# Windowed attention on half tiles of the matrix engine: plain fp32 queries and keys kept resident, weights packed two triangles to a tile

## The chip, the cores and the metric

The kernel runs on one core of one Trainium2 chip. The core has a matrix engine (TensorE, PE in the profile, with its weight loads as PEld), a vector engine (VectorE, DVE), a scalar engine (ScalarE, ACT), GpSimd (POOL) and SyncE (SP), which issues all the transfers here. The metric is device time in microseconds (us), lower is better; the time before is the median of three runs.

## The reference

Three blocks run one behind the other: attention, a token mixing block, and a Fourier mixing block with a two-layer perceptron. The change is in the attention alone, with 2 batches, 8 heads, 768 positions, head size 64:

```python
scores = scale * np.matmul(q, k.transpose(0, 1, 3, 2))
is_sink = pos[None, :] < n_sink                      # 4 sinks
in_window = (rel >= 0) & (rel < window)              # rel = query - key, window 128
scores = np.where(is_sink | in_window, scores, -1e9)
a = softmax(scores)                                  # row sum + 1e-9 in the divisor
attn_out = np.matmul(a, v)
```

With tiles of 128 positions a query tile sees its own key tile (the lower triangle of it), the key tile before it (the upper triangle of it), and the four sinks.

## The kernel before, in words

The work of attention is cut into 48 units: a unit is one tile of 128 queries (j = 0 to 5) of one pair of heads (a = 0, 1) of one batch. Two units are a duo (24 of them), six units a pair of heads (8 of them). Each engine runs through an order written out by hand, a step `st` for each unit; the engines meet by semaphores.

For a unit, in order:

- `score` (PE): for each head two products with 260 key columns. The query operand `q_st` stacks a rounded half and a remainder on its 128 rows, and the keys exist as `k_hi2` and `k_lo2`, each twice over on the 128 rows. ACT rounds queries and keys (`round_qk`), DVE makes the remainder of the queries (`q_rest`), POOL that of the keys (`k_rest`), pair by pair into two slots, and SP loads a pair only when the pair two before it is used up.
- `mask_max` (DVE, L762): adds the mask, writes `e_sb`, and gets the row's extreme, one instruction for each head.
- `exps` (ACT, L586): the exponential, with its row sum.
- `invert` (DVE, L771 and L773), once for a duo: row sum + 1e-9, reciprocal.
- `normalise_duo` (POOL, L499 and L505), once for a duo: multiplies `e_sb` by the reciprocal into `p_sb`, and the sinks' columns into `ps_sb`.
- `turn` (PE, L1056 and L1053): transposes the weights of a unit, 128x128 at a time, into one of the two banks 4 and 5.
- `copy_turned` and `copy_sinks` (DVE L781 and L788, or ACT L596): move them to `pt_sb` and `sk_sb`.
- `weigh` (PE): four products in plain fp32 with the values (two for j = 0), each over all 128 output rows with zeros beside the head's values, and from j = 2 on one more for the sinks of a whole duo's rows (16 rows). A product in plain fp32 is two passes in the profile.
- `round_x` (ACT, L600) and `rest_x` (DVE, L792), once for a duo: the result as a rounded half and a remainder, out of bank 6 or 7.

PE takes, at each step, `score(st)`, `weigh(st - 7)`, `turn(st - 5)`. All matrix products share the helper line L1020. After the last `weigh` ACT goes on to round the token weights (L283) and to the sine; `angles(0)` is the first product of the next block, and `reduce(0)` its range reduction on DVE.

Of the kernel before, what the change touches and what calls it, by code (L numbers as in the profile page):

```python
# [28 lines left out]
ALU = mybir.AluOpType  # L29
# [28 lines left out]
def build(nc, qT, kT, v, v_sinks, w_theta, w_tok, w_ch, dft_d, dft_s, w12, eye, out, n_sink, window):  # L58
# [16 lines left out]
    with ctx:  # L75
# [27 lines left out]
        rowsum = at("rowsum", small + 384, [P, UNITS * 2])  # L103
# [29 lines left out]
        PR, ER, TR = 4, 8, 4  # L133
# [8 lines left out]
        q_in = next_at("q_in", [P, 2, 2, S])  # L142
        k_in = next_at("k_in", [P, 2, 2, NS * KT])
        q_st = next_at("q_st", [P, 2, 2, S], F32R)
        k_hi2 = next_at("k_hi2", [P, 2, 2, NS * KT], F32R)
        k_lo2 = next_at("k_lo2", [P, 2, 2, NS * KT], F32R)
        pt_sb = next_at("pt_sb", [P, TR, 2, 2 * P])
# [5 lines left out]
        p_sb = next_at("p_sb", [P, PR, 2, KT + P])  # L153
        mask = next_at("mask", [P, 3, KT + P])
        v_sink = next_at("v_sink", [P, 2, B, NPAIR, P])
        ps_sb = next_at("ps_sb", [P, 2, P])
        sk_sb = next_at("sk_sb", [P, 2, P])
# [52 lines left out]
        bank = [ctx.enter_context(nc.psum_tensor(f"bank{i}", [P, 512], F32)) for i in range(8)]  # L210
# [4 lines left out]
        eye_in, sink_in, idle_zero = sem("eye_in"), sem("sink_in"), sem("idle_zero")  # L215
        eye_rounded, mask_zero, mask_made = sem("eye_rounded"), sem("mask_zero"), sem("mask_made")
        qk_in = [[sem(f"qk_in{i}_{sl}") for sl in range(2)] for i in range(6)]
        v_in = [sem(f"v_in{i}") for i in range(2)]
        qk_hi, k_lo, q_lo = sem("qk_hi"), sem("k_lo"), sem("q_lo")
        scores, masked, exped = sem("scores"), sem("masked"), sem("exped")  # L220
        sum_eps, inverted, normed = sem("sum_eps"), sem("inverted"), sem("normed")
        turned, pt_even, pt_odd, sk_copied = sem("turned"), sem("pt_even"), sem("pt_odd"), sem("sk_copied")
        pv, xhi_done, xlo_done = sem("pv"), sem("xhi_done"), sem("xlo_done")
# [94 lines left out]
        LAG_TURN, LAG_PV = 5, 7  # L318
        LAG_EXP, LAG_ROUND_X = 1, 7
        LAG_NORM = 2  # L320
        LAG_COPY = {"act": 6, "dve": 5}
        LAG_INVERT, LAG_REST_X = 1, 7
        LAG_SINKS = 5

        QK_STEP = {"act": 1, "dve": 2, "pool": 2}
        WARM_UP = 14

        def copier(u):

            return "dve" if u % 2 or u % NS == 2 else "act"  # L330

        def qk_pieces(n):

            cuts = (0, NH, NS) if n else (0, 1, NH, NS)
            return [(kq, t0, t1) for t0, t1 in zip(cuts, cuts[1:]) for kq in "kq"]

        def qk_piece(n, i):
            kq, t0, t1 = qk_pieces(n)[i]
            w = KT if kq == "k" else P
            return kq, slice(t0 * w, t1 * w)  # L340

        def qk_count(n, j):

            before = sum(len(qk_pieces(m)) for m in range(n)) // 2
            return before + 1 + [t0 <= j < t1 for kq, t0, t1 in qk_pieces(n) if kq == "k"].index(True)

        def qk_before(n):
            return sum(len(qk_pieces(m)) for m in range(n))

        def next_pieces(st, engine):  # L350


            n, i = divmod(st - QK_STEP[engine], NS)
            if not (0 <= n < PAIRS - 1 and i < 4) or (engine, i % 2) in (("pool", 1), ("dve", 0)):
                return []
            return [(n + 1, i)]

        def sink_bank(u):

            return bank[6 + u // 2 % 2][0:4 * n_sk, 2 * P:3 * P]  # L360
# [14 lines left out]
        def sinks_before(u):  # L375

            return u // NS * (NS // 2 - 1) + u % NS // 2 - 1

# [35 lines left out]
        def _(sp):  # L416
# [7 lines left out]
            def load_pair(n):  # L424
                b, p, sl = n // NPAIR, n % NPAIR, n % 2
                if n >= 2:
                    for sem_ in (k_lo, q_lo):
                        sp.wait_ge(sem_, qk_count(n - 2, NS - 1))
                for i in range(len(qk_pieces(n))):
                    kq, part = qk_piece(n, i)  # L430
                    src = (kT if kq == "k" else qT)[b, p]
                    sp.dma_start((k_in if kq == "k" else q_in)[:, sl, :, part], src[:, :, part]).then_inc(qk_in[i][sl], 16)  # L432
                if n == 0:
                    sp.dma_start(eye_f[:], eye).then_inc(eye_in, 16)
                sp.dma_start(v_sb[b][:, p], v[b, p]).then_inc(v_in[sl], 16)

            load_pair(0)
            if n_sink:
                sp.dma_start(v_sink[0:4 * n_sk], v_sinks).then_inc(sink_in, 16)
# [16 lines left out]
        def _(pool):  # L456
            nc.gpsimd.memset(mask[:], 0.0).then_inc(mask_zero, 1)
            pool.wait_ge(mask_zero, 1)
            steps = 1

# [12 lines left out]
            for view, value in ((mask[:, 0, 0:n_sink], 0.0), (mask[:, 1, 0:n_sink], 0.0),  # L473
                                (mask[:, 1, P:KT], MASKED), (mask[:, 2, P + n_sink:KT], MASKED)):
                if view.shape[1]:
                    nc.gpsimd.memset(view, value).then_inc(mask_zero, 1)
                    steps += 1
            pool.wait_ge(mask_zero, steps)
            nc.gpsimd.memset(rowinv[:], 0.0).then_inc(mask_made, 1)
            pool.wait_ge(mask_made, 1)  # L480
            def k_rest(n, i):
                sl = n % 2
                _, part = qk_piece(n, i)
                pool.wait_ge(qk_hi, qk_before(n) + i + 1)
                if n >= 2:
                    pool.wait_ge(scores, NS * (n - 1))
                nc.gpsimd.tensor_tensor(k_lo2[:, sl, :, part], k_in[:, sl, :, part],
                                        k_hi2[:, sl, :, part].bitcast(F32), ALU.subtract).then_inc(k_lo, 1)

            def normalise_duo(d):  # L490
                j = 2 * (d % (NS // 2))
                slot, e_slot = 2 * d % PR, 2 * d % ER
                pool.wait_ge(inverted, d + 1)
                if 2 * d >= PR:
                    pool.wait_ge(turned, 2 * d - PR + 2)
                inv = rowinv[:, 4 * d:4 * d + 4].rearrange("p (u a) -> p u a", u=2)
                for first_u, n_u, W in ((0, 1, P), (1, 1, KT + P)) if j == 0 else ((0, 2, KT + P),):
                    us = slice(first_u, first_u + n_u)
                    last = nc.gpsimd.tensor_tensor(  # L499
                        p_sb[:, slot:slot + 2][:, us, :, 0:W].rearrange("p u a w -> p (u a) w"),  # L500
                        e_sb[:, e_slot:e_slot + 2][:, us, :, 0:W].rearrange("p u a w -> p (u a) w"),
                        inv[:, us].rearrange("p u a -> p (u a)").unsqueeze(2).broadcast_to([P, 2 * n_u, W]), ALU.mult)
                if j and n_sink:

                    last = nc.gpsimd.tensor_tensor(  # L505
                        ps_sb[:, d % 2, 0:4 * n_sk].rearrange("p (u s) -> p u s", u=4),
                        e_sb[:, e_slot:e_slot + 2, :, P:KT].rearrange("p u a w -> p (u a) w"),
                        inv.rearrange("p u a -> p (u a)").unsqueeze(2).broadcast_to([P, 4, n_sk]), ALU.mult)
                last.then_inc(normed, 1)

            for i in (0, 2, 4):
                k_rest(0, i)
            for st in range(UNITS + LAG_NORM):
                for n, i in next_pieces(st, "pool"):
                    k_rest(n, i)
                if st >= LAG_NORM and (st - LAG_NORM) % 2:
                    normalise_duo((st - LAG_NORM) // 2)

            def whole_x(t):
                b, s = t // NS, t % NS  # L520
                if t == 0:
                    pool.wait_ge(xlo_done, DUOS // 2)
                elif t == 1:
                    pool.wait_ge(xlo_done, DUOS)
                    pool.wait_ge(pv, UNITS)
                elif t > 2:
                    pool.wait_ge(theta_mm, t - 1)
# [3 lines left out]

            whole_x(0)
# [38 lines left out]
        def _(act):  # L571
            def round_qk(n, i):
                sl = n % 2
                kq, part = qk_piece(n, i)
                act.wait_ge(qk_in[i][sl], 16 * (n // 2 + 1))
                if n >= 2:
                    act.wait_ge(scores, NS * (n - 1))
                raw, hi = (k_in, k_hi2) if kq == "k" else (q_in, q_st)
                nc.scalar.copy(hi[:, sl, :, part], raw[:, sl, :, part]).then_inc(qk_hi, 1)

            def exps(u):
                _, _, j = unit(u)
                act.wait_ge(masked, u + 1)
# [6 lines left out]
            def copy_turned(u):  # L590
                _, _, j = unit(u)
                act.wait_ge(turned, u + 1)
                if u >= TR:
                    act.wait_ge(pv, u - TR + 1)
# [763 lines left out]
```

## Time and profile before

| | |
|---|---|
| time before, three runs | 644.70, 646.48, 647.68 us; median 646.48 |
| the profiled execution | 644.78 us, span 643.0 us |
| mean granted clock of TensorE | 0.986 |
| busy in the span | PE 615.3, DVE 326.4, ACT 224.6, POOL 206.5 us |
| stretch of the attention | from 7.2 us (first score product) to 131.2 us (last weighing product) |

The span runs from the first to the last instruction, and the profiled execution took 1.8 us around it. Busy times are summed over groups of instructions that may overlap, and the ends of PE's instructions are modelled, so the distance between two starts tells more of PE than a duration.

### The profile page before, as it was taken

Reading aid. Unit: us, or ns where it says so; the run is one execution under the profiler, and the core shown is the slowest. Engines: PE = TensorE matmul, PEld = TensorE weight load, DVE = VectorE, ACT = ScalarE, POOL = GpSimd, SP = SyncE. Lnnn points to the kernel's source line nnn. Section 1 sums busy time; section 2 is a strip of 40 time slices with the busy share of each in tenths; the row PEclk is TensorE's granted clock in tenths of the full one; section 3 lists DMA queues with packets and bytes.
Section 4 is the critical chain, followed back from the end, with each engine's and each line's share of the span. In section 5 each row is a group of like instructions: output and inputs, shape, how many; then the busy total and the mean of one; then the engine's idle time right before and its main releaser. Section 6 shows DMA issues by size and latency. Waiting matters only on the chain.

```text
span 643.0 us, 8839 instructions
## 1 busy us (share of the span) xinstructions
PE 615.3 (96%) x3414; PEld 531.2 (83%) x3414; DVE 326.4 (51%) x657; ACT 224.6 (35%) x483; POOL 206.5 (32%) x155
## 2 busy tenths in 40 slices
PE   5889999969999999999899999999999999999998
PEld 4778888858888888899899988888888888888886
DVE  3999998477765744449878951113211122211112
ACT  5877887254432422232423533332110112111110
POOL 5878786354334333206320545440000000000000
PEclk9699999999999999999999999999999999999999
DMA  8944460012110000204100243320100000100001
GB/s 268 350 143 138 144 229 1 1 50 99 50 65 1 1 0 1 83 1 131 34 1 2 67 129 101 99 65 1 65 1 0 1 2 0 66 1 1 0 1 65
DMA packets 16666, 39.50 MB, mean 61 GB/s; under 512 B 1376, under 2 KB 10208, under 8 KB 16608
## 3 DMA queue, kind: packets, MB, share of 16 engines
q1 hardware_dynamic: 16624, 38.93, 17.9%
q8 instruction: 27, 0.44, 0.3%
q14 instruction: 15, 0.12, 0.1%
HBM read 35.78 MB, written 3.15 MB: 61 GB/s over the span
## 4 chain that ended last, share of the span: by engine, by line
PE 80%; DVE 11%; issue 3%; ACT 2%; DMA 2%; POOL 1%; SPq 1%; DVEq 0%; POOLq 0%
PE bank L1020 74%; PE bank L1056 3%; DVE x L805 2%; DMA k_in<-kT 1%; DVE x L801 1%; PE bank L1099 1%; DVE fold_lo L885 1%; DVE e_sb L762 1%; DVE wth_lo L303 1%; SPq L432 1%; DVE bn L924 1%; PE bank L1053 1%; PE bank L1171 1%; DVE x_lo L792 1%; DVE x_lo L878 1%
## 5 line engine op out<-in xcount | busy, mean ns | idle before, releaser
L1003 DVE SCALAR_TENSOR_TENSOR h_lo<-bank,h_hi 128x512 fp32r<-128x512 f32 x48 | 33.2, 691 | 199.8 <-ACT h_hi L730 199.8
L730 ACT ACTIVATE h_hi<-bank 128x512 fp32r<-128x512 f32 x48 | 28.7, 598 | 212.4 <-PE bank L1020 212.4
L1020 PE MATMUL bank<-w_hi,h_hi 128*128 128x512 f32 x192 | 75.7, 394 | 0.0
L1020 PE MATMUL bank<-un_hi,w_hi 128*128 128x512 f32 x192 | 75.2, 392 | 0.5 <-DVE un_lo L955 0.5
L1020 PE MATMUL bank<-un_lo,w_hi 128*128 128x512 f32 x192 | 75.0, 390 | 0.0
L1020 PE MATMUL bank<-w_lo,h_hi 128*128 128x512 f32 x192 | 74.9, 390 | 0.0
L1020 PE MATMUL bank<-un_hi,w_lo 128*128 128x512 f32 x192 | 74.8, 390 | 0.0
L1020 PE MATMUL bank<-w_hi,h_lo 128*128 128x512 f32 x192 | 74.8, 390 | 0.0
L297 POOL TENSOR_TENSOR w_lo<-stage_mlp,w_hi 128x512 fp32r<-128x512 f32 x32 | 41.2, 1308 | 61.1 <-ACT w_hi L283 61.1
L586 ACT ACTIVATE e_sb<-e_sb,negmax 128x260 f32<-128x260 f32 (+1 forms) x96 | 46.6, 487 | 17.0 <-DVE negmax L762 17.0
L499 POOL TENSOR_TENSOR p_sb<-e_sb,rowinv 128x1040 f32<-128x1040 f32 (+2 forms) x32 | 43.7, 1376 | 22.9 <-PE bank L1056 11.9
L1020 PE MATMUL bank<-tok_hi,z_hi 128*128 128x512 f32 x192 | 50.7, 345 | 0.0
L1020 PE MATMUL bank<-pt_sb,v_sb 128*128 128x128 f32 x352 | 48.7, 280 | 1.3 <-DVE sk_sb L788 1.1
L1020 PE MATMUL bank<-tok_lo,z_hi 128*128 128x512 f32 x192 | 49.6, 340 | 0.0
L1020 PE MATMUL bank<-tok_hi,z_lo 128*128 128x512 f32 x192 | 49.3, 338 | 0.0
L1020 PEld LDWEIGHTS bank<-pt_sb,v_sb 128*128 128x128 f32 x352 | 44.4, 196 | 1.9 <-issue 1.8
L1020 PEld LDWEIGHTS bank<-un_hi,w_hi 128*128 128x128 f32 x192 | 36.0, 188 | 8.3 <-issue 0.7
L1020 PEld LDWEIGHTS bank<-un_hi,w_lo 128*128 128x128 f32 x192 | 36.1, 188 | 7.9
L1020 PEld LDWEIGHTS bank<-w_hi,h_lo 128*128 128x128 f32 x192 | 36.0, 188 | 7.8
L1020 PEld LDWEIGHTS bank<-un_lo,w_hi 128*128 128x128 f32 x192 | 36.0, 188 | 7.6
L1020 PEld LDWEIGHTS bank<-w_hi,h_hi 128*128 128x128 f32 x192 | 36.1, 188 | 7.5
L1020 PEld LDWEIGHTS bank<-w_lo,h_hi 128*128 128x128 f32 x192 | 36.1, 188 | 7.3
(130 smaller groups left out, 1312.0 us busy)
## 6 DMA issues: line engine op xcount, KB each, us to landing
stage_mlp<-w SPq DMA_DIRECT2D x16, 512.0 KB, 3.3
k_in<-kT SPq DMA_DIRECT2D x15, 396.0 KB, 5.9
q_in<-qT SPq DMA_DIRECT2D x15, 384.0 KB, 6.3
v_sb<-v SPq DMA_DIRECT2D x8, 576.0 KB, 7.5
stage<-w_tok SPq DMA_DIRECT2D x6, 768.0 KB, 4.1
out<-u SPq DMA_DIRECT2D x12, 256.0 KB, 2.1
stage<-dft_s SPq DMA_DIRECT2D x3, 768.0 KB, 4.3
stage<-w_theta SPq DMA_DIRECT2D x2, 512.0 KB, 10.0
```

The costliest lines, as they stand in the source:

```text
L297: last = nc.gpsimd.tensor_tensor(lo, src, hi.bitcast(F32), ALU.subtract)
L303: last = nc.vector.tensor_tensor(lo, src, hi.bitcast(F32), ALU.subtract)
L432: sp.dma_start((k_in if kq == "k" else q_in)[:, sl, :, part], src[:, :, part]).then_inc(qk_in[i][sl], 16)
L499: last = nc.gpsimd.tensor_tensor(p_sb[:, slot:slot + 2][:, us, :, 0:W].rearrange("p u a w -> p (u a) w"), e_sb[:, e_slot:e_slot + 2][:, us ...
L586: last = nc.scalar.activation(e, e, ACT.Exp, bias=negmax[:, 2 * u + a:2 * u + a + 1], scale=-1.0, accum_out=rowsum[:, 2 * u + a:2 * u + a ...
L730: nc.scalar.activation(h_hi[:, g % 3], bank[UP_BANK[g % 3]][:], ACT.Relu).then_inc(hhi_done, 1)
L762: last = nc.vector.tensor_tensor_reduce(out=e_sb[:, u % ER, a, 0:W], in0=bank[2 * (u % 2) + a][:, 0:W], in1=mask[:, min(j, 2), 0:W], scale ...
L792: nc.vector.tensor_tensor(duo_x(x_lo, d), bank[6 + d % 2][:, 0:2 * P], duo_x(x_hi, d).bitcast(F32), ALU.subtract).then_inc(xlo_done, 1)
L805: nc.vector.tensor_tensor(y, y, x_lo[b][:, m, cols].bitcast(F32), ALU.add).then_inc(x2_done, 1)
L1003: nc.vector.scalar_tensor_tensor(out=h_lo[:, g % 3], in0=bank[UP_BANK[g % 3]][:], scalar=0.0, in1=h_hi[:, g % 3].bitcast(F32), op0=ALU.max ...
L1020: return pe.matmul(o, lhsT, rhs, start=start, stop=stop, skip_group_check=True)
L1056: last = pe.transpose(bank[4 + u % 2][:, (2 * i + a) * P:(2 * i + a + 1) * P], p_sb[:, u % PR, a, i * KT:i * KT + P], eye_f[:])
```

## The change

The rounded and remainder copies of queries and keys are gone, and with them `round_qk`, `q_rest` and `k_rest`: the scores are made in plain fp32 from `q_in` and `k_in`, head 0 on rows 0 to 63 and head 1 on rows 64 to 127, one product (two passes) for each head. All 8 pairs have places of their own, so SP's loads wait for no slot, and only the half of the doubled rows that is used is loaded. The two triangles of a query row (own key tile and key tile before) are added into one tile of 128 columns (POOL, a first instruction in `normalise_duo`), so that a duo has four tiles and one of sinks. `turn` is done once for a duo, with ten transposes of 64 rows, the lower half into bank 4, the upper into bank 5. `unpack` (DVE) reads both banks twice, times a mask for the own triangle and times a mask for the other, into `pt_own` and `pt_prev`; ACT copies no turned weights any more. `weigh` makes, for each unit, own, previous and sink parts, each as two products with 64 output rows (head 0 to rows 0 to 63 of the bank, head 1 to rows 64 to 127). The order by units becomes an order by slots `sl` of one duo.

```diff
-        LAG_TURN, LAG_PV = 5, 7
...
-        WARM_UP = 14
+        LAG_TURN, LAG_PV = 3, 4
+        WARM_UP = 7
+        FIRST = 2
...
             def load_pair(n):
...
+                    for a in range(2):
+                        rows = slice(a * DH, (a + 1) * DH)
+                        sp.dma_start(k_in[rows, n, t0 * KT:t1 * KT],
+                                     kT[b, p][rows, a, t0 * KT:t1 * KT]).then_inc(done, 16)
+                        sp.dma_start(q_in[rows, n, t0 * P:t1 * P],
+                                     qT[b, p][rows, a, t0 * P:t1 * P]).then_inc(done, 16)
...
             def normalise_duo(d):
...
+                pool.wait_ge(exped, 2 * d + 2)
+                e_late = e[:, first_u:2]
+                nc.gpsimd.tensor_tensor(<e_late own columns>, <same>, <e_late second tile's columns>, ALU.add)
                 pool.wait_ge(inverted, d + 1)
...
             def invert(d):
-                nc.vector.tensor_scalar_add(rowsum[:, cols], rowsum[:, cols], 1e-9).then_inc(sum_eps, 1)
+                nc.vector.tensor_reduce(out=rowinv[:, cols], in_=rowsum[:, cols], axis=mybir.AxisListType.X,
+                                        op=ALU.add).then_inc(sum_eps, 1)
...
+            def unpack(d):
+                dve.wait_ge(turned, d + 1)
+                nc.vector.tensor_tensor(pt_own[:, d % PTR, :, 0:n], rows, own_mask[:, kind, :, 0:n], ALU.mult)
+                nc.vector.tensor_tensor(pt_prev[:, d % PTR, :, first_t:4], rows[:, :, first_t:4],
+                                        <prev_mask, broadcast>, ALU.mult).then_inc(unpacked, 1)
...
         # VectorE
+            for sl in range(DUOS + LAG_PV + 1):
+                mask_max(2 * sl)
+                unpack(sl - LAG_TURN)
+                invert(sl - 1)
+                if sl in (5, 6):
+                    split_lo(dve, first["theta"] + sl - 5)
+                rest_x(sl - LAG_PV - 1)
+                mask_max(2 * sl + 1)
+                if sl == DUOS + LAG_PV:
+                    reduce(0)
...
         # ScalarE
+            for sl in range(DUOS + LAG_PV + 1):
+                exps(2 * sl - 1)
+                exps(2 * sl)
...
+                round_x(sl - LAG_PV - 1)
...
         # TensorE
             def score(u):
+                    rows = slice(a * DH, (a + 1) * DH)
+                    last = mm(bank[2 * (u % 2) + a][:, 0:W], q_in[rows, n, j * P:(j + 1) * P],
+                              k_in[rows, n, k0:k0 + W], start=True, stop=True)
...
+            def turn(d):
+                if d:
+                    pe.wait_ge(unpacked, d)
...
+                    for h in range(2):
+                        rows = slice(h * HP, (h + 1) * HP)
+                        last = pe.transpose(bank[4 + h][:, i * HP:(i + 1) * HP], tile[rows], eye_f[rows, rows])
...
+            def weigh(d):
+                pe.wait_ge(unpacked, d + 1)
+                if d >= 2:
+                    pe.wait_ge(xlo_done, d - 1)
...
+                    for i, part in enumerate(parts):
+                        for a in range(2):
+                            o = bank[6 + d % 2][a * DH:(a + 1) * DH, u * P:(u + 1) * P]
+                            last = mm(o, *part(a), start=(i == 0), stop=(i == len(parts) - 1))
...
+            for sl in range(DUOS + LAG_PV):
+                weigh(sl - LAG_PV)
+                score(2 * sl)
+                turn(sl - LAG_TURN)
+                score(2 * sl + 1)
+                if sl == DUOS + LAG_TURN - 1:
+                    angles(0)
```

Each call stands under a bound on `sl` that is left out above; operands in angle brackets are shortened.

## Rows read from the trace of the kernel before

**Rows 1.** The page: busy time of the engines over the span.

```profile
PE 615.3 (96%) x3414; PEld 531.2 (83%) x3414; DVE 326.4 (51%) x657; ACT 224.6 (35%) x483; POOL 206.5 (32%) x155
```

**Rows 2.** Windows: start:end, width, busy by engine, PEclk, DMA share, GB/s.

```profile
20.00:30.00 10.00, 9.57 (x50) 8.89 (x51) 9.83 (x31) 7.81 (x24) 8.52 (x8) 0.62 0.96 321
60.00:70.00 10.00, 9.72 (x79) 8.84 (x77) 9.12 (x34) 8.00 (x27) 8.33 (x6) 1.00 0.40 124
```

**Rows 3.** The chain that ended last: start, length, what.

```profile
41.61 0.27 PE bank L1053
...
106.74 0.27 PE bank L1053
```

**Rows 4.** Groups by line and form, 0 to 150 us: busy, mean ns | idle before.

```profile
L586 ACT ACTIVATE e_sb<-e_sb,negmax 128x260 f32<-128x260 f32 x80 | 40.3, 505 | 14.7 <-DVE negmax L762 14.7
L487 POOL TENSOR_TENSOR k_lo<-k_in,k_hi 128x792 fp32r<-128x792 f32 x15 | 33.5, 2230 | 5.4 <-ACT k_hi L579 5.4
L499 POOL TENSOR_TENSOR p_sb<-e_sb,rowinv 128x1040 f32<-128x1040 f32 x16 | 30.7, 1920 | 19.0 <-PE bank L1056 11.9 <-DVE rowinv L773 7.1
L752 DVE TENSOR_TENSOR q_st<-q_in,q_st 64x768 fp32r<-64x768 f32 x15 | 17.9, 1192 | 1.2 <-ACT q_st L579 0.8
L771 DVE TENSOR_SCALAR rowsum<-rowsum 128x4 f32<-128x4 f32 x24 | 12.2, 507 | 4.1 <-ACT e_sb L586 4.1
L499 POOL TENSOR_TENSOR p_sb<-e_sb,rowinv 128x520 f32<-128x520 f32 x8 | 8.4, 1054 | 0.0
L303 DVE TENSOR_TENSOR wth_lo<-stage,wth_hi 128x1024 fp32r<-128x1024 f32 x2 | 4.0, 2009 | 0.1
```

**Rows 5.** Timeline, PE around one unit: start, length, line, operation.

```profile
72.68 0.28 PE L1020 MATMUL bank<-k_hi,q_st 128*128 128x260 f32 x1
72.80 0.28 PE L1020 MATMUL bank<-k_lo,q_st 128*128 128x260 f32 x1
72.92 1.05 PE L1020 MATMUL bank<-pt_sb,v_sb 128*128 128x128 f32 x8
73.90 0.48 PE L1020 MATMUL bank<-sk_sb,v_sink 16*128 16x128 f32 x2
74.32 0.66 PE L1056 MATMUL bank<-eye_f,p_sb 128*128 128x128 f32 x4
74.73 0.36 PE L1020 MATMUL bank<-k_hi,q_st 128*128 128x260 f32 x1
```

**Rows 6.** Timeline, DVE in two duos.

```profile
75.28 0.68 DVE L781 COPY pt_sb<-bank 128x512 f32<-128x512 f32 x1
75.87 0.41 DVE L792 TENSOR_TENSOR x_lo<-bank,x_hi 128x256 fp32r<-128x256 f32 x1
76.20 0.42 DVE L762 CUSTOM_DVE_ANT_0 e_sb<-bank,mask 128x260 f32<-128x260 f32 x1
76.55 0.42 DVE L762 CUSTOM_DVE_ANT_0 e_sb<-bank,mask 128x260 f32<-128x260 f32 x1
...
108.98 0.15 DVE L771 TENSOR_SCALAR rowsum<-rowsum 128x4 f32<-128x4 f32 x1
109.17 0.18 DVE L773 RECIPROCAL rowinv<-rowsum 128x4 f32<-128x4 f32 x1
109.28 0.69 DVE L781 COPY pt_sb<-bank 128x512 f32<-128x512 f32 x1
```

**Rows 7.** Timeline, the second load and the instruction that waited for it.

```profile
1.44 0.59 SPq L432 DMA_DIRECT2D q_in<-qT  x1
...
4.55 0.41 ACT L579 CAST q_st<-q_in 128x256 fp32r<-128x256 f32 x1 [0.73 <-DMA q_in<-qT]
```

**Rows 8.** Timeline, the end of the attention and what follows.

```profile
130.72 0.48 PE L1020 MATMUL bank<-sk_sb,v_sink 16*128 16x128 f32 x2
...
134.30 0.64 ACT L642 ACTIVATE sin_half<-theta 128x512 f32<-128x512 f32 x1
```

**Rows 9.** Timeline, PE after an idle stretch; the idle time is in brackets.

```profile
17.59 0.56 PE L1020 MATMUL bank<-k_hi,q_st 128*128 128x260 f32 x1 [4.08 <-DVE negmax L762]
```

More of the change, by code:

```diff
@@ L208, in build @@
             w2_lo.append(at(f"w2_lo{f}", w2_place(f) + WT // 2, [P, D], F32R))
-        bank = [ctx.enter_context(nc.psum_tensor(f"bank{i}", [P, 512], F32)) for i in range(8)]
+        banks = ctx.enter_context(nc.psum_tensor("banks", [P, 8, 512], F32))
+        bank = [banks[:, i] for i in range(8)]
         def sem(name):
@@ L481, in k_rest @@
[L481 to L488, printed above, removed]
+                edges = {0: [(mask[:, 0, 0:n_sink], 0.0)],
+                         1: [(mask[:, 1, 0:n_sink], MASKED), (mask[:, 1, P + n_sink:KT], MASKED)],
+                         2: [(mask[:, 2, P + n_sink:KT], MASKED)]}[var]
@@ new lines, in _ @@
+                for view, value in edges:
+                    if view.shape[1]:
+                        nc.gpsimd.memset(view, value).then_inc(mask_zero, 1)
+                        steps += 1
+                pool.wait_ge(mask_zero, steps)
+                nc.gpsimd.memset(rowinv[:], 0.0).then_inc(mask_made, 1)
+            nc.gpsimd.memset(ps_sb[:], 0.0).then_inc(mask_zero, 1)
+            nc.gpsimd.memset(own_mask[:], 1.0).then_inc(mask_zero, 1)
+            nc.gpsimd.memset(prev_mask[:], 1.0).then_inc(mask_zero, 1)
@@ new lines, in _ @@
+            steps += 3
+            pool.wait_ge(mask_zero, steps)
+            for view, n in ((own_mask[:, 0, :, 2:4], 2), (own_mask[:, 1, :, 0:4], 4)):
+                nc.gpsimd.affine_select(out=view, in_=view, compare_op=ALU.is_ge, fill=0.0, base=0,
+                                        pattern=[[HP, 2], [0, n], [1, HP]],
+                                        channel_multiplier=-1).then_inc(parts_made, 1)
+            nc.gpsimd.affine_select(out=prev_mask[:], in_=prev_mask[:], compare_op=ALU.is_ge, fill=0.0, base=-1,
+                                    pattern=[[-HP, 2], [-1, HP]], channel_multiplier=1).then_inc(parts_made, 1)
@@ L503, in normalise_duo @@
[L503 to L517, printed above, removed]
+                first_u = 0 if j else 1
@@ L530, in whole_x @@
                                         x_lo[b][:, :, cols].bitcast(F32), ALU.add).then_inc(xf_made, 1)
+            for d in range(DUOS):
+                normalise_duo(d)
             whole_x(0)
@@ L1041, in score @@
                 last.then_inc(scores, 1)
-            def turn(u):
-                _, _, j = unit(u)
-                if u == 0:
+            def turn(d):
+                if d == 0:
                     pe.wait_ge(eye_in, 16)
-                pe.wait_ge(normed, u // 2 + 1)
-                if u >= 2:
-                    pe.wait_ge(pt_odd if u % 2 else pt_even, u // 2)
-                if u >= 4:
-                    pe.wait_ge(xlo_done, u // 2 - 1)
-                if j >= 2 and u % 2 == 0 and n_sink:
-                    pe.transpose(sink_bank(u), ps_sb[:, u // 2 % 2, 0:4 * n_sk], eye_f[:])
-                for i in range(len(keytiles(j))):
-                    for a in range(2):
-                        last = pe.transpose(bank[4 + u % 2][:, (2 * i + a) * P:(2 * i + a + 1) * P],
-                                            p_sb[:, u % PR, a, i * KT:i * KT + P], eye_f[:])
-                last.then_inc(turned, 1)
@@ L1060, in weigh @@
-            def weigh(u):
-                b, p, j = unit(u)
-                n = u // NS
-                pe.wait_ge(v_in[n % 2], 16 * (n // 2 + 1))
-                if u == 0 and n_sink:
-                    pe.wait_ge(sink_in, 16)
-                pe.wait_ge(pt_odd if u % 2 else pt_even, u // 2 + 1)
-                if j >= 2 and n_sink:
-                    pe.wait_ge(sk_copied, sinks_before(u) + 1)
-                o = bank[6 + u // 2 % 2][:, u % 2 * P:(u % 2 + 1) * P]
-                kts = keytiles(j)
-                sinks = j >= 2 and n_sink
-                for i, kt in enumerate(kts):
-                    for a in range(2):
-                        last = mm(o, v_sb[b][:, p, kt, a * DH:a * DH + P], pt_sb[:, u % TR, i, a * P:(a + 1) * P],
-                                  start=(i == 0 and a == 0), stop=(not sinks and i == len(kts) - 1 and a == 1))
-                if sinks:
-                    last = mm(o, v_sink[0:4 * n_sk, u % 2, b, p], sk_sb[0:4 * n_sk, u // 2 % 2], stop=True)
+                pe.wait_ge(normed, d + 1)
@@ new lines, in turn @@
+                if d:
+                    pe.wait_ge(unpacked, d)
+                tiles = [p_sb[:, d % PR, i // 2, i % 2] for i in range(4)]
+                if n_sink:
+                    tiles.append(ps_sb[:, d % PR])
+                for i, tile in enumerate(tiles):
+                    for h in range(2):
+                        rows = slice(h * HP, (h + 1) * HP)
+                        last = pe.transpose(bank[4 + h][:, i * HP:(i + 1) * HP], tile[rows], eye_f[rows, rows])
+                last.then_inc(turned, 1)
```

274 lines of the change are left out of this document (104 added, 170 removed).

## The prediction, made before the changed kernel was run

> **What bounds the kernel now.** The page comes first: PE is busy for 96% of the span and no other engine for more than 51% [rows 1]. That is a mean over unlike stages, so the windows come next. Inside the attention PE and DVE are both full, 9.72 and 9.12 of 10 us, with ACT and POOL at eight tenths [rows 2]. The chain of waits decides between them: from about 40 us on it runs along PE alone, and its pattern repeats with the pair of heads. The same transpose of the sinks stands in it at 41.61 and at 106.74 us, five pairs apart, so a pair takes 65.13 / 5 = 13.03 us, and a duo 4.34 us [rows 3]. The order of before lets PE work five to seven units behind, so no engine waits long for another.
>
> The prices of PE are read from distances between starts. A pass of 260 columns with rounded operands takes 0.12 us, a plain fp32 product of 128 columns takes two passes in 0.98 / 4 = 0.245 us (0.1225 each), and a 128x128 transpose takes 0.41 / 4 = 0.10 us [rows 5].
>
> **The change, part by part.**
>
> *Work off ACT, POOL and DVE.* The rounding on ACT, the key remainders on POOL (33.5 us) and the query remainders on DVE (17.9 us) go away [rows 4]. The 0.5 us for a row sum that 4 elements need (0.15 us at best, rows 6) shows DVE waiting for POOL's long instructions; POOL's are now shorter. A duo then needs 4 x 0.5 + 0.3 = 2.3 us of ACT, and of POOL two instructions of 512 columns at 1.05 us and a small one, 2.3 us [rows 4]. Both are under the duo's 4.34 us, so I count them as nothing; they are hidden behind DVE and PE, and would cost only if a duo fell below 2.3 us.
>
> *DVE per duo.* From distances in [rows 6]: 512 columns out of PSUM take 0.59 us, 256 take 0.33 us, so 128 more columns cost 0.13 us. `mask_max` is two of 0.35 us for a unit. `unpack` reads 640 and then 512 columns: 0.72 + 0.59 = 1.31 us. `invert` is 0.30 us, `rest_x` 0.41 us to its end. Four masks, `unpack`, `invert` and `rest_x` are 3.4 us, less than 4.34 us. Were DVE alone the bound, the attention would be 20 us shorter.
>
> *But the order makes a ring.* `weigh(d)` waits for `unpack(d)`, and also for `rest_x(d - 2)`, because bank 6 or 7 must be free. Both stand in the DVE slot just before PE's slot of `weigh(d)`. Behind `weigh(d)` in PE's queue stands `score(2 sl)`, and the next DVE slot begins with the mask of that score. So in each slot DVE's mask, `unpack`, `invert`, `rest_x` and PE's `weigh`, `score` follow one another; only the second mask, the transposes and the second score run beside them. Before, no such ring was that short. DVE's part is 0.70 + 1.31 + 0.30 + 0.41 = 2.72 us.
>
> *PE's part of the ring.* A full duo weighs 12 products of 128 columns, 24 passes. No row shows two products on different halves of the array, so this is bounded: one after the other, 24 x 0.1225 = 2.94 us; side by side, where one head's second pass overlaps the other's first, 13 x 0.1225 = 1.59 us. A score pass in plain fp32 has 260 / 128 x 0.1225 = 0.24 us; with the 0.16 us that the row's 0.28 us lies over its distance, a unit's score takes 3 x 0.24 + 0.16 = 0.88 us side by side, 1.12 us in sequence. I take side by side: the two heads share neither rows of the array (score) nor columns (weigh), and a pair of halves is the work of one whole pass of [rows 5].
>
> The Trainium skill, TensorEngine Tiling (Array Packing), section Key Properties, says that different tiles can run in parallel; by it the weighing is 1.6 us as taken, and no row here can show it.
>
> *Changing the shape of the tile.* The sinks' product has 16 rows where its neighbours have 128, and takes 74.32 - 73.90 = 0.42 us instead of 0.245 [rows 5]: two changes cost 0.17 us, one 0.09. The new order changes twice in a slot, once inside the ring: 0.09 us.
>
> The same page and section say that changing the tiling mode drains TensorE; the 0.17 us agree with it.
>
> *Transposes.* Ten for a duo, 64 rows by 128 columns. At 0.10 us each they take 1.0 us in sequence, 0.5 us side by side. In the ring they matter only if they end later than the mask that runs beside them (0.70 us): zero to 0.4 us a slot. I take zero, with the halves side by side as above.
>
> *The ring's sum.* 2.72 + 1.59 + 0.09 + 0.88 = 5.28 us for a full duo. In a pair the first duo saves: mask of 128 columns 0.28, `unpack` 0.26, four products fewer 0.49, its score 0.37, together 1.40. A pair: 3 x 5.28 - 1.40 = 14.4 us, 1.4 more than before's 13.03.
>
> *Beginning.* The scores need no rounding any more. The second load ended its issue at 2.03 us and was there at 4.55 [rows 7]; the fourth issue ends at about 3.3 us, so the first score starts at some 5.8 us instead of 7.2. Slots 0 to 3 have no weighing; each is a chain of score, two masks, exponentials and `invert`, about 3 us. Slot 4 begins at 15.5 to 20 us; PE had fallen to its lower clock there before, after 4.08 us without work [rows 2, 9], and little work may do the same. I take 18.5. The resident loads wait for nothing and arrive earlier than needed; I count them as hidden.
>
> *Sum to the last weighing.* Twenty slots from 4 to 23: 20 x 5.28 = 105.6; less 6 x (0.28 + 0.26 + 0.49) and 6 x 0.37 for the first duos (8.4), less 1.4 at both ends (no `rest_x` in slot 4, no score after 23), and 3 us more for the two remainders of theta's weights, about 2 us each [rows 4], of which a part fills gaps: 98.8 us. Then three slots without scores, each transposes 0.9, `unpack` 1.3, `rest_x` 0.4, `weigh` 1.6, and `angles(0)` with 3.2 us ahead of the last `weigh`: 13.5 us. The last weighing ends at 18.5 + 98.8 + 13.5 = 130.8 us; before it was 130.72 + 0.42 = 131.1 us [rows 8].
>
> *Behind it.* `reduce(0)` now stands behind `rest_x(23)`: 0.4 for the rounding, 0.4 for the remainder, four instructions of 512 columns at 0.59 us, 3.2 to 3.6 us until the sine, which before began 134.30 - 131.14 = 3.2 us after the last weighing [rows 8]: 0.3 us more. The rest of the kernel is untouched.
>
> The sum is 130.8 - 131.1 + 0.3 = 0: 644.8 us against the profiled execution's own 644.78. That execution lies 1.7 us under the median, so the runs should centre between 644.8 and 646.5; I say 646.
>
> **The rivals.** All of them turn on the ring, which multiplies an error of 0.16 us by 20.
>
> *The halves do not overlap.* Then the ring is 2.72 + 2.94 + 0.09 + 1.12 = 6.9 us and the transposes add 0.4: 20 x 2.0, less 3 for the first duos, plus 5 at the end, +42 us, 688 us. For it: no row shows an overlap. Against it: the halves share no part of the array.
>
> *They overlap in part*: rows but not columns (weigh 1.35 us longer, 20 x 1.35 + 4 - 3 = +28 us, 674 us), or only the transposes in sequence (20 x 0.4 + 1 = +9 us, 655 us). The first form decides for slower from 0.16 us a slot on, so it is the likeliest way to a slower kernel.
>
> *The ring is shorter.* A weight load of 64 columns is half of one that now stands before each pass; if a pass needs just its columns at the rate of the 260-column pass (0.12 us for 260, so 0.118 for 128 columns twice, perhaps 0.11), the weighing loses 0.15 us and the score 0.05; 20 x 0.2 = 4 us, and a start at the higher clock takes 3 more: 638 us. For it: PE's starts in [rows 5] lie 15 ns a pass over that rate.
>
> *The clock falls.* PE would idle for about 1.8 us in each slot. At 1.2 GHz instead of 2.4 the weighing and the score add 2.3 us a slot, +46 us, 691 us. Against it: the fall in the rows came after 4.08 us of idleness, with PE 9.57 of 10 us busy as it recovered at 0.62 [rows 2, 9].
>
> *DVE alone is the bound.* If the ring were not there, DVE with its 3.4 us a duo would be last: 24 x 0.9 us less than now, some 625 us. For it: all emptying of PSUM is now on DVE, [rows 6] price it, and ACT has half of each slot free. Against it: the waits of `weigh` as they are written.
>
> The Trainium skill, TensorEngine Tiling (Array Packing), section PSUM Bottleneck, says that tiling speeds TensorE but not the emptying of PSUM; by that rule this rival is what one would expect.
>
> **Chances.** Overlap with the ring at 5.1 to 5.5 us, the forecast: 0.50 (its own range 639 to 652; of it faster 0.14, same 0.24, slower 0.12). Shorter ring 0.13 and DVE alone 0.02, faster. Overlap in part 0.20, no overlap 0.12, the clock 0.03, all slower. Half a per cent, 3.2 us, is about what a measurement here can tell from no change. So faster 0.29, same 0.24, slower 0.47. The range runs from 634 (the shorter ring with some more of the start) to 676 us (rows overlap, columns do not) and leaves out no overlap, the clock, and a little below.
>
> **What would show it.** Right: DVE idle once a slot, 1.5 us or so, released by a score of PE; PE idle once a slot, released by `rest_x`; distances of about 5.3 us between two `unpack`s of full duos; a full weighing of 24 passes in about 1.6 us. Wrong: a weighing near 2.9 us (no overlap), `unpack` waiting for the transposes, the granted clock under 1.00 beyond 30 us, or slots near 3.5 to 4.5 us, which would mean that the ring is not there.

## The result, and the profile after

The changed kernel takes 668.37 us (median of four runs, 661.63 to 671.16) against 646.35 us (four runs, 644.70 to 647.68): a ratio of 1.033, with a 95% interval of 1.029 to 1.037. It is slower by 3.3%. The forecast, 646 us and so no change, was wrong. That the time lies inside the stated range of 634 to 676 us is luck: its upper end stood for halves that overlap in rows but not in columns, and the clock, which decided, was left out of it. The profiled execution took 669.16 us, 24.4 more than that of before, with a mean granted clock of 0.941 where before had 0.986.

The page of the changed kernel: busy time, and the granted clock in 40 slices of 16.7 us.

```profile
PE 599.8 (90%) x3551; PEld 507.1 (76%) x3551; DVE 305.3 (46%) x642; ACT 195.7 (29%) x433; POOL 179.0 (27%) x169
...
PEclk7867777768999999999999999999999999999999
```

Against [rows 1] every engine is busy for less time, and the kernel is slower. The second line says where to look: the clock stays at six to eight tenths over the first nine slices, which are the attention. The windows, with the columns of [rows 2]:

```profile
10.00:20.00 10.00, 4.55 (x28) 2.69 (x30) 4.44 (x24) 5.15 (x21) 4.86 (x6) 0.50 1.03 268
...
60.00:70.00 10.00, 7.58 (x70) 6.35 (x72) 4.22 (x18) 3.55 (x13) 4.84 (x6) 0.69 0.11 46
```

From 10 to 20 us the clock is at half. From 60 to 70 us PE was full at 1.00 before [rows 2]; now it has 7.58 of 10 us, at a clock of 0.69, and DVE has fallen from 9.12 to 4.22. The chain (start, length, what) shows the ring that the prediction described, one weighing with its score after each `rest_x`:

```profile
9.25 7.88 DMA q_in<-qT
...
17.17 0.82 PE banks L959 x4
...
23.09 0.43 DVE e_sb L703
...
25.36 2.19 PE banks L959 x28
...
77.43 3.82 PE banks L959 x28
...
84.13 3.43 PE banks L959 x28
...
89.91 1.76 PE banks L959 x20
...
94.55 3.81 PE banks L959 x28
```

At 25.36 us weighing and score take 2.19 us, at 77.43 us the same 28 passes take 3.82. A pair is 94.55 - 77.43 = 17.12 us; 14.4 was predicted, and before it was 13.03 [rows 3]. PE's timeline inside that pair, the idle time before an instruction in brackets:

```profile
25.36 0.44 PE L959 MATMUL banks<-pt_own,v_sb 128*64 128x128 f32 x4 [1.52 <-DVE pt_prev L732]
...
26.82 0.71 PE L959 MATMUL banks<-k_in,q_in 64*128 64x260 f32 x4
...
84.13 0.54 PE L959 MATMUL banks<-pt_own,v_sb 128*64 128x128 f32 x4 [2.11 <-DVE x_lo L738]
...
86.73 0.80 PE L959 MATMUL banks<-k_in,q_in 64*128 64x128 f32 x4
...
89.91 0.66 PE L959 MATMUL banks<-pt_own,v_sb 128*64 128x128 f32 x8 [1.44 <-DVE x_lo L738]
...
90.94 0.71 PE L959 MATMUL banks<-k_in,q_in 64*128 64x260 f32 x4
...
138.16 0.69 PE L995 MATMUL banks<-eye_f,p_sb 64*128 64x64 f32 x8
```

A full weighing of 24 passes takes 26.82 - 25.36 = 1.46 us at the full clock (1.59 predicted: the halves do run side by side) and 86.73 - 84.13 = 2.60 us at 84 us. Windows of 1 us over the same gaps tell why:

```profile
83.00:84.00 1.00, 0.00 (x0) 0.00 (x0) 0.96 (x5) 0.44 (x3) 0.25 (x2) 1.00 0.00 0
84.00:85.00 1.00, 0.87 (x10) 0.90 (x12) 0.67 (x4) 0.29 (x1) 0.96 (x1) 0.67 0.00 0
85.00:86.00 1.00, 1.00 (x14) 1.00 (x12) 0.00 (x0) 0.81 (x4) 0.12 (x1) 0.50 0.00 0
...
87.00:88.00 1.00, 1.00 (x16) 1.00 (x18) 0.42 (x3) 0.00 (x0) 0.15 (x1) 0.63 0.00 0
...
89.00:90.00 1.00, 0.09 (x2) 0.12 (x4) 0.97 (x5) 0.26 (x1) 0.47 (x2) 1.00 0.00 0
90.00:91.00 1.00, 1.00 (x18) 0.83 (x18) 0.45 (x4) 0.51 (x2) 0.75 (x1) 1.00 0.00 0
```

PE stands still for 2.11 us ahead of 84.13 us. The granted clock is still 1.00 in the gap; it falls to 0.50, which is 1.2 GHz, just after the weighing begins, and returns to 2.4 GHz in the window from 87 us, when that slot's work is nearly done. After the shorter gap from 88.5 to 89.91 it does not fall. This repeats: between 60 and 136 us all ten gaps of 2.10 to 2.11 us are followed by 0.50, and all four of 1.44 to 1.48 us by 1.00.

The Trainium skill, TensorE: Matmul & The Clock Gate, section "HAM oscillation — how this bites in real kernels", describes such a kernel: bursts of products shorter than the wait for a transfer behind them, so that each burst starts at the low clock. The windows above agree that a burst runs at the low clock after such a wait. In two points this trace differs: the wait is one for another engine, and the burst, from 77.43 to about 82.0 us, is longer than the 2.11 us of waiting behind it.

DVE, and the end of the attention, in the timeline:

```profile
81.27 0.43 DVE L703 CUSTOM_DVE_ANT_0 e_sb<-banks,mask 128x260 f32<-128x260 f32 x1 [3.29 <-PE banks L959]
...
81.97 0.82 DVE L731 TENSOR_TENSOR pt_own<-banks,own_mask 128x640 f32<-128x640 f32 x1
82.71 0.68 DVE L732 TENSOR_TENSOR pt_prev<-banks,prev_mask 128x512 f32<-128x512 f32 x1
83.30 0.15 DVE L715 TENSOR_REDUCE rowinv<-rowsum 128x4 f32<-128x8 f32 x1
...
153.44 0.37 ACT L553 CAST x_hi<-banks 128x256 fp32r<-128x256 f32 x1 [0.33 <-PE banks L959]
...
157.77 0.63 ACT L588 ACTIVATE sin_half<-theta 128x512 f32<-128x512 f32 x1 [1.28 <-DVE theta L767]
```

DVE waits 3.29 us for PE's slow slot and is otherwise as priced: the first reading of `unpack` takes 82.71 - 81.97 = 0.74 us (0.72 predicted), and from the mask at 81.27 to the weighing at 84.13 us DVE's part of the ring is 2.86 us (2.72 predicted). The row sum, 0.5 us a piece before [rows 4], takes 0.15 us.

### The profile page after: what moved, and what is told of

The parts are those of the page before. It is cut to its first block, busy times and chain, and to the rows that moved or that the text cites. A ratio compares the mean times of both kernels' runs of the same rounds, so it can differ in the third digit from the quotient of the medians.

```text
span 667.4 us, 8926 instructions
## 1 busy us (share of the span) xinstructions
PE 599.8 (90%) x3551; PEld 507.1 (76%) x3551; DVE 305.3 (46%) x642; ACT 195.7 (29%) x433; POOL 179.0 (27%) x169
## 4 chain that ended last, share of the span: by engine, by line
PE 77%; DVE 16%; issue 3%; DMA 2%; SPq 1%; ACT 1%; POOL 0%; POOLq 0%; DVEq 0%
PE banks L959 75%; DVE pt_own L731 2%; DVE pt_prev L732 2%; DVE x L751 2%; DVE x_lo L738 1%; DVE e_sb L703 1%; DMA q_in<-qT 1%; DVE x L747 1%; PE banks L1041 1%; DVE bn L863 1%; DVE fold_lo L824 1%; DMA stage_mlp<-w 1%; PE banks L1114 1%; SPq L394 1%; DVE x_lo L817 1%
## 5 line engine op out<-in xcount | busy, mean ns | idle before, releaser
L959 PE MATMUL banks<-w_hi,h_hi 128*128 128x512 f32 x192 | 75.7, 394 | 0.0
L959 PE MATMUL banks<-un_hi,w_hi 128*128 128x512 f32 x192 | 75.2, 392 | 0.4 <-DVE un_lo L894 0.4
L959 PE MATMUL banks<-un_lo,w_hi 128*128 128x512 f32 x192 | 75.0, 390 | 0.0
L959 PE MATMUL banks<-w_lo,h_hi 128*128 128x512 f32 x192 | 74.9, 390 | 0.0
L959 PE MATMUL banks<-un_hi,w_lo 128*128 128x512 f32 x192 | 74.8, 390 | 0.0
L959 PE MATMUL banks<-w_hi,h_lo 128*128 128x512 f32 x192 | 74.8, 389 | 0.0
L959 PE MATMUL banks<-tok_hi,z_hi 128*128 128x512 f32 x192 | 50.3, 343 | 0.0
L959 PE MATMUL banks<-tok_lo,z_hi 128*128 128x512 f32 x192 | 50.0, 342 | 0.0
L959 PE MATMUL banks<-tok_hi,z_lo 128*128 128x512 f32 x192 | 49.3, 338 | 0.0
L959 PE MATMUL banks<-k_in,q_in 64*128 64x260 f32 (+1 forms) x192 | 37.9, 486 | 7.6 <-DMA q_in<-qT 6.9
```

Of the source, the lines that this page charges most:

```text
L959: return pe.matmul(o, lhsT, rhs, start=start, stop=stop, skip_group_check=True)
```

## Experiments

Two theories stood at the start. *Clock*: the ring is as forecast, and the 22 us come from the clock that falls in the gaps. *Ring*: its waits cost what is lost, whatever the clock. A third question was whether the halves really overlap, and a fourth why slot 4 began 4.6 us late.

**e1_fill: fill PE's gaps.** Eight products of zeros, which nothing reads, stand at the end of PE's slots 4 to 23. The signal `pv`, which lets `round_x` start, moves behind them.

```diff
                     score(2 * sl + 1)
+                if LAG_PV <= sl < DUOS:
+                    for _ in range(8):
+                        last = mm(bank[6 + sl % 2][:, 256:512], busy[:, 0:P], busy[:], start=True, stop=True)
+                    last.then_inc(pv, 1)
```

> Eight products of 256 columns on zeros are added at the end of each TensorE slot from 4 to 23, in the time in which TensorE waits for rest_x; nothing of the result hangs on them. Clock theory: the ring is as forecast, and the excess comes from TensorE's clock, which falls after each idle stretch of 2 to 3 us; with 1 to 2 us of it filled the clock stays at 1.00 from 30 to 140 us, a pair of heads takes 13.9 to 14.3 us instead of 17.1, and the kernel 643 to 650 us. Ring theory: the waits alone make the slots long, the clock is a symptom; then the pair stays at 17 us or grows by the added work, 665 to 680 us.

Measured: 649.17 us (nine runs), ratio to before 1.005 (1.003 to 1.006). The clock is 1.00 from 30 to 120 us. Windows, chain and timeline of this kernel:

```profile
60.00:90.00 30.00, 25.30 (x318) 20.66 (x319) 19.70 (x82) 15.41 (x58) 14.82 (x20) 1.00 0.01 2
```

```profile
88.08 1.98 PE banks L961 x28
...
92.40 1.76 PE banks L961 x20
```

```profile
22.38 0.43 DVE L705 CUSTOM_DVE_ANT_0 e_sb<-banks,mask 128x260 f32<-128x260 f32 x1 [2.38 <-PE banks L961]
...
102.11 0.44 PE L961 MATMUL banks<-pt_own,v_sb 128*64 128x128 f32 x4 [0.96 <-DVE x_lo L740]
...
117.59 0.46 PE L997 MATMUL banks<-eye_f,p_sb 64*128 64x64 f32 x8
...
132.68 0.37 ACT L554 CAST x_hi<-banks 128x256 fp32r<-128x256 f32 x1 [0.33 <-PE banks L961]
...
137.01 0.64 ACT L589 ACTIVATE sin_half<-theta 128x512 f32<-128x512 f32 x1 [1.28 <-DVE theta L769]
```

More work on PE makes the kernel 19 us faster. The pair is 102.11 - 88.08 = 14.03 us, close to the 14.4 predicted, and still limited by `rest_x`. The difference of 17.12 - 14.03 = 3.09 us is that of the two slow slots alone: 3.82 - 2.19 and 3.43 - 1.98, together 3.08. The clock theory holds. The length of a gap alone is not the rule: here one of 2.10 us, which ended at 30.85 us, left the clock at 1.00.

**e3_rest_first: a shorter gap in place of a filled one.** `rest_x` moves ahead of `unpack` on DVE, and `round_x` ahead of the second exponential on ACT.

```diff
                     mask_max(2 * sl)
+                if sl > LAG_PV:
+                    rest_x(sl - LAG_PV - 1)
                 if 0 <= sl - LAG_TURN < DUOS:
                     unpack(sl - LAG_TURN)
...
-                if sl > LAG_PV:
-                    rest_x(sl - LAG_PV - 1)
```

> In VectorE's slot rest_x moves ahead of unpack and invert, and in ScalarE's slot round_x ahead of the second exponential; weigh then waits for unpack alone. The ring loses 0.7 us (invert 0.3, rest_x 0.4), and so does TensorE's idle stretch. Ring theory without the clock: 20 slots by 0.7 us, 14 us less, 654 us. Clock theory: the idle stretches fall to 1.4 to 2.5 us, some of the falls of the clock go with them, and more than 14 us come back, 635 to 650 us.

Measured: 646.41 us (median of ten runs, 640.46 to 650.95); ratio to before, from nine of them, 0.998 (0.996 to 1.000). PE's timeline and windows:

```profile
71.69 0.44 PE L960 MATMUL banks<-pt_own,v_sb 128*64 128x128 f32 x4 [1.80 <-DVE pt_prev L733]
...
84.81 0.44 PE L960 MATMUL banks<-pt_own,v_sb 128*64 128x128 f32 x4 [1.80 <-DVE pt_prev L733]
```

```profile
60.00:90.00 30.00, 19.03 (x275) 14.73 (x274) 22.44 (x91) 16.28 (x64) 16.05 (x22) 1.00 0.01 1
```

PE is idle in each slot, without filling, and in the profiled execution (642.66 us) all sixteen gaps of 1.25 to 1.80 us between 45 and 111 us leave the clock at 1.00. From 30 us to there it fell once, in a gap of 2.42 us that ended at 39.20 us. A pair is 84.81 - 71.69 = 13.12 us, 4.00 less than in the changed kernel: 3.09 of that are the clock, as in e1_fill, and 0.91 the ring's own shortening. That is 0.3 us a slot where 0.7 was expected, because `rest_x` only changes its place: its 0.34 us now stand in the chain ahead of `unpack`. So of the 22 us gained some 6 are the ring (0.3 us in twenty slots), and the rest is the clock.

**e5_same_half: no overlap.** Starting from e1_fill, head 1's products go to the same 64 output rows as head 0's, in other columns. This leaves rows 64 to 127 of the attention's result without values.

```diff
-                            o = bank[6 + d % 2][a * DH:(a + 1) * DH, u * P:(u + 1) * P]
+                            o = bank[6 + d % 2][0:DH, a * 2 * P + u * P:a * 2 * P + (u + 1) * P]
...
```

> The kernel with the filled wait (whose clock stays up), but head 1's weighing goes to the same 64 output columns of the array as head 0's, into other columns of the bank; rows 64 to 127 of the result are left out, so the rest of the kernel works on other numbers. Overlap theory: the halves run beside each other only when they are different halves; then a full weighing takes 24 passes by 0.11 us, 2.6 us or more at the higher clock, instead of 1.46, a slot grows by some 1.1 us and the kernel to 670 to 675 us. Half-load theory: a pass is short because its weight load has 64 columns; then the weighing stays at 1.5 us and the kernel at 649 us.

Measured: 678.92 us (one run), 30 us over e1_fill and 4 us over what was expected, at a clock of 1.00 from 30 to 120 us. PE's timeline:

```profile
87.40 0.62 PE L961 MATMUL banks<-pt_own,v_sb 128*64 128x128 f32 x4 [0.96 <-DVE x_lo L740]
...
90.13 0.49 PE L961 MATMUL banks<-k_in,q_in 64*128 64x128 f32 x4
```

The weighing takes 90.13 - 87.40 = 2.73 us where it took 1.46 (0.11 us a pass). So the overlap is real, and it is one of halves of output columns; the rule on different tiles that the prediction cited from the Trainium skill, TensorEngine Tiling (Array Packing), section Key Properties, and that no row of before could show, is borne out.

**e4_by_head: the heads one behind the other.** The changed kernel, with all products of head 0 issued before those of head 1.

```diff
-                    for i, part in enumerate(parts):
-                        for a in range(2):
+                    for a in range(2):
+                        for i, part in enumerate(parts):
```

> The loops over parts and heads in weigh are exchanged: all parts of head 0, then all of head 1, so that neighbouring passes are on the same half. If the halves overlap only where neighbours alternate, a full weighing of 24 passes takes 2.3 to 2.6 us at the higher clock instead of 1.45, and the kernel is slower unless the longer work keeps the clock up: 670 to 690 us, or about 660 with the clock up. If the short passes come from the half weight loads and not from overlap, the weighing stays at 1.45 us and the time at 668 us.

Measured: 672.83 us (one run), clock 0.946. PE's timeline:

```profile
25.38 0.40 PE L959 MATMUL banks<-pt_own,v_sb 128*64 128x128 f32 x2 [1.51 <-DVE pt_prev L732]
25.62 0.27 PE L959 MATMUL banks<-pt_prev,v_sb 128*64 128x128 f32 x1
25.63 0.32 PE L959 MATMUL banks<-pt_own,v_sb 128*64 128x128 f32 x1
...
27.09 0.71 PE L959 MATMUL banks<-k_in,q_in 64*128 64x260 f32 x4
```

Neither theory of the expectation came true: at the full clock (1.00 from 25 to 28 us) a full weighing took 27.09 - 25.38 = 1.71 us, against 1.46 in the changed kernel and 2.73 on one half. The rows show why: a pass of the previous tile at 25.62 us and one of the own tile at 25.63 us, 10 ns apart, though issued head by head. Most passes of the two heads still ran side by side, so this kernel could not tell overlap from none; e5_same_half did. Its one time, 672.83 us, lies just above the four of the changed kernel (661.63 to 671.16) and decides nothing.

**e2_weigh_last: open the ring.** PE takes the score before the weighing.

```diff
-                if sl >= LAG_PV:
-                    weigh(sl - LAG_PV)
                 if sl < DUOS:
                     score(2 * sl)
...
                     score(2 * sl + 1)
+                if sl >= LAG_PV:
+                    weigh(sl - LAG_PV)
```

> Only TensorE's order within a slot changes: score, turn, score, and then weigh, which stood first. The score that VectorE's next slot begins with no longer stands behind a weigh that waits for VectorE. Ring theory and clock theory agree that the ring is gone: VectorE's 3.4 us of work set the slot, 3.5 to 4.0 us, the clock stays at 1.00, attention ends at 115 to 125 us instead of 153, the kernel takes 632 to 642 us. Rival: the slots are long because the halves do not overlap enough, or TensorE stays at its lower clock with 6 us of work in a slot; then a slot keeps 5 us or more and the kernel stays above 650 us.

Measured: 618.53 us (four runs), ratio to before 0.957 (0.956 to 0.959), better than expected. Windows, and PE's timeline in the same place of two neighbouring pairs:

```profile
20.00:30.00 10.00, 7.83 (x108) 6.04 (x108) 9.90 (x39) 7.92 (x26) 7.02 (x9) 0.97 1.04 241
...
60.00:90.00 30.00, 24.98 (x342) 19.06 (x338) 27.95 (x115) 19.75 (x79) 19.38 (x26) 1.00 0.01 4
```

```profile
17.16 0.80 PE L959 MATMUL banks<-k_in,q_in 64*128 64x128 f32 x4 [5.21 <-DMA q_in<-qT]
...
68.36 0.44 PE L959 MATMUL banks<-pt_own,v_sb 128*64 128x128 f32 x4
...
78.73 0.44 PE L959 MATMUL banks<-pt_own,v_sb 128*64 128x128 f32 x4
```

A pair is 78.73 - 68.36 = 10.37 us, DVE is busy for 27.95 of 30 us, and the clock is full. With nothing but the order of four calls changed, the rival "DVE alone is the bound" (625 us) comes true. The ring, not its clock, was worth the 31 us between e1_fill and this kernel.

**e6_hold and e7_hold_warm: the start.** In the chain the first score of slot 3, which is that of the second pair, waits for this pair's queries, 7.88 us from issue to landing. e6_hold is e2_weigh_last with queries and keys of the first two pairs ahead of all other loads, and theta's weights held back until they are there; e7_hold_warm has 14 products ahead of the first score in place of 7.

```diff
+            load_qk(0)
+            load_qk(1)
+            sp.dma_start(eye_f[:], eye).then_inc(eye_in, 16)
+            load_v(0)
...
+            load_v(1)
+            sp.wait_ge(qk_in[1], 64)
             load_chunk(0)
```

> The kernel with weigh last, and the loads in another order: queries and keys of pairs 0 and 1 first, then the values and the identity, and the issuing of all later loads waits until pair 1's queries and keys have landed. If the first score of pair 1 starts at 17 us only because the later loads share the transfer engines with it, it now starts at 11 to 13 us and the kernel loses 4 to 6 us: 613 to 615 us. If the loads of 64 rows are slow by themselves, pair 1 lands at 15 us or later and the time stays within 2 us of 618.5.

> As the one before, with 14 products of warming in place of 7, as the kernel before the change had. If the lower clock from 10 to 20 us costs the start something, 1 to 2 us less than with 7. If VectorE and the transfers set the start, no difference, or up to 2 us more, because the first score then waits for the warming to end at about 7 us.

Measured: 615.37 us (ratio 0.952, 0.949 to 0.955) and 616.35 us (0.953, 0.951 to 0.955). The second pair's first score starts at 12.53 instead of 17.16 us; of these 4.6 us 3.2 arrive, and the time lies 0.4 us over what was expected: in the chain of e6_hold ACT now waits until 12.2 us for the identity of the transposes. More products ahead raise the clock of the first 10 us from 0.90 to 1.00 and change the time by nothing that can be told.

**e8_whole_rows and e9_whole_hold: loads of 128 rows.** e2_weigh_last and e6_hold, with the two heads one above the other in memory and one transfer for both.

```diff
-                    for a in range(2):
-                        rows = slice(a * DH, (a + 1) * DH)
-                        sp.dma_start(k_in[rows, n, t0 * KT:t1 * KT],
-                                     kT[b, p][rows, a, t0 * KT:t1 * KT]).then_inc(done, 16)
...
+                    sp.dma_start(k_in[:, n, t0 * KT:t1 * KT],
+                                 kT[b, p][:, 0, t0 * KT:t1 * KT]).then_inc(done, 16)
...
```

> The order with the weighing last, and queries and keys loaded in one transfer of 128 rows where it had two of 64 (the same bytes per row; the two heads lie one above the other in memory). Theory 'half height': transfers of 64 rows are what kept the saturated DMA engines at 263 GB/s from 10 to 20 us and 250 GB/s from 30 to 60 us, where the kernel before moved 358 GB/s from 10 to 20; with 128 rows the rate from 10 to 20 us rises to 340 or more, the loads are through well before 60 us, the first score of the second pair starts at 11 to 13 us instead of 17.2, and the time is 614 to 616 us. Rival 'row length or traffic': the rate stays at 250 to 280 GB/s with the engines full; six issues fewer (3.7 us of the SP queue) still bring that score to 14 to 16 us, and the time is 616 to 618 us.

> The same loads of 128 rows with the reordered loads (queries and keys of the first two pairs ahead of all else, theta's weights held back). Theory 'half height': first score of the second pair at 9 to 11 us instead of 12.5, the identity for the transposes some 3 us earlier, 612 to 614 us. Rival 'row length or traffic': the shorter issue alone brings the identity 3 us earlier as well, but the rate from 10 to 20 us stays near 300 GB/s; 613 to 615 us. If both this and the other kernel end alike, holding the weights back is worth nothing once the loads are whole.

Measured: 614.18 us (ratio 0.950, 0.947 to 0.953) and 612.16 us (0.948, 0.946 to 0.950), the fastest kernel here; both are inside what was expected. Windows and PE's timeline of e8_whole_rows:

```profile
20.00:30.00 10.00, 8.26 (x98) 6.62 (x98) 9.92 (x32) 5.88 (x21) 7.09 (x7) 0.83 1.03 404
...
40.00:50.00 10.00, 8.33 (x116) 6.32 (x112) 9.27 (x40) 6.45 (x27) 6.82 (x9) 1.00 0.01 4
```

```profile
12.24 0.80 PE L957 MATMUL banks<-k_in,q_in 64*128 64x128 f32 x4 [2.47 <-DMA q_in<-qT]
```

With the engines equally full (1.03 and 1.04) the transfers move 404 GB/s from 20 to 30 us where, with those of 64 rows among them, they moved 241; from 10 to 20 us it is 410 against 263. They are through by 40 us instead of near 60. "Half height" was right. The Trainium skill, DMA: Bandwidth & Descriptors, section "Rules for kernel authors", advises one transfer of 128 partitions in place of two to disjoint halves, because both use the same engines. The two windows agree with the advice; why the rate is lower with the engines as busy stays open.

## Why the prediction was wrong, step by step

The sum against the traces, in us; the third column is e1_fill, the changed kernel at the full clock.

| term | predicted | changed kernel | clock kept up |
|---|---|---|---|
| slot 4 begins | 18.5 | 23.1 | 22.4 |
| slots 4 to 23 | 98.8 | 115.1 | 95.2 |
| three slots, to the last weighing | 13.5 | 15.3 | 15.1 |
| from there to the sine | 3.5 | 4.3 | 4.3 |
| sine begins | 134.3 | 157.8 | 137.0 |

They are read from the first mask of slot 4, the transposes at 138.16 (117.59) behind the last weighing that a score no longer follows, ACT's cast at 153.44 (132.68), and the sine.

**The step that failed is the clock: the sum priced the ring at 2.4 GHz throughout, and the rival "The clock falls" was given 0.03.** That rival was dismissed because the one fall in the rows came after 4.08 us of idleness [rows 9]. This is one example and no bound, and it was read wrongly. Finer windows of the kernel before, with the columns of [rows 2], show where in that gap the clock fell:

```profile
13.00:13.50 0.50, 0.50 (x4) 0.29 (x3) 0.00 (x0) 0.00 (x0) 0.00 (x0) 1.00 1.07 379
13.50:14.00 0.50, 0.01 (x1) 0.00 (x0) 0.00 (x0) 0.27 (x1) 0.00 (x0) 1.00 1.07 384
14.00:14.50 0.50, 0.00 (x0) 0.00 (x0) 0.00 (x0) 0.50 (x2) 0.00 (x0) 0.52 1.06 380
```

PE stopped at 13.51 us (its last start of 13.23 and 0.28), and the clock was at half from about 14.0 us on: some half a microsecond into the gap, not at its end, with an earlier gap of 2.36 us before the last burst. So the trace before did not say that a gap of 1.8 us was safe. In the changed kernel the gap was 2.1 us where 1.8 was forecast, and from 60 us on each gap of that length was followed by half the clock. The price of 46 us was for all slots at 2.3 us each; two of three fell, they cost 1.63 and 1.45 us, and the other weighing of each pair kept the full clock. It accounts for 115.1 - 95.2 = 19.9 us of the 24.4 in the profiled executions. The prediction had named the sign, a granted clock under 1.00 beyond 30 us. It gave "slower" the largest chance, 0.47, but 0.44 of that for other reasons.

- **The ring was right.** Its order and both idle places are there as described. PE's part is 2.19 us at the full clock (2.56 predicted, with the switch), DVE's 2.86 (2.72); 14.03 us a pair against 14.4, 3.6 us less over twenty slots. Its PE part was overpriced: 24 passes and the switch are 1.46 us, where 1.68 was taken. This is what the rival of a shorter ring said, at 0.11 us a pass; its argument of 15 ns a pass does not follow from the figures beside it, for 0.1225 lies only 4.5 ns over 0.118 us.
- **The halves overlap**, as taken; the rivals without it or with a part of it (0.32 together) are excluded: the weighing of 1.46 us needs the columns side by side, as e5_same_half shows, and the score's four passes take 27.36 - 26.82 = 0.54 us at the full clock, where one behind the other was priced at 4 x 0.24 us.
- **"The resident loads are hidden" was wrong**: the second pair's loads, 64 rows each, were late for slot 3, and slot 4 began 4.6 us late. e6_hold and e8_whole_rows took away 3.2 and 4.4 us by way of the loads, in the order with the weighing last. What part of the 4.6 us was the half clock from 10 to 20 us was not separated.
- **Behind slot 23** the sum was 2.6 us short. Its own terms do not give the 13.5 us: three slots of 4.2 us are 12.6, and 15.8 with the 3.2 us of `angles(0)`; 15.1 were measured with the clock kept up. Another part is in `reduce(0)`, where two of four instructions of 512 columns took 0.96 and 1.40 us instead of 0.59; why is open.
- **DVE alone as the bound** did not happen in this order, as argued, but one exchange on PE made it so. That opening the forecast ring was itself worth 31 us, more than the clock that it brought down, was not seen.

So the 22 us between the medians are 19 us of clock (668.37 - 649.17) and 3 us of a late start and a longer tail, less what the shorter passes gave back.

## What to carry to other kernels

When an edit leaves TensorE waiting in every round of a loop, price the round at half the clock as well, even if the trace before shows a fall only in a longer gap, and look in fine windows at where in that gap it fell. To find the wait, look for the ring, the shortest loop of waits through two engines, and at which call in one engine's fixed order closes it; here the exchange of a score and a weighing was worth 50 us, more than everything else tried. Cutting a load to the half of the rows that is needed can cost nearly as much time in the DMA engines as the whole: here the rate was 0.6 of that of whole loads.

## What the runs showed of the hardware that was not expected

- At 84 us the clock fell as the work came back, not in the gap, and the length of the gap alone does not tell whether or when it falls: in the changed kernel one of 3.24 us ahead of 31.57 us left it at 1.00, and in the next, of 2.70 us, it fell before the work came back at 37.02 us. What decides it stays open.
- Passes issued head by head ran side by side on the two halves (e4_by_head): a full weighing took 1.71 us, against 1.46 with the heads in turn and 2.73 on one half.
- Loads in transfers of 64 rows kept the engines as busy as in transfers of 128 for 0.6 of the rate (241 and 404 GB/s, from 20 to 30 us).
